# Slots, load order and the first split of w_out in a fused attention, mixture and feed-forward kernel

## The edit

The raw and low parts of w_out move from slots 9 and 10 to 7 and 8, and the high parts from 7 and 8 to 9 and 10. The loads alternate between columns of w_in and rows of w_out, and the wait for the end of the experts' second w1 stands ahead of the third part of w_out. The first `w_high` on ScalarE moves from behind the second half of the experts to between its ReLU and the copy of its second layer. The first `w_low` is cut in two: rows 0 and 1 ahead of the first stacking, rows 2 and 3 in the old place, and TensorE waits for the second piece at its third group of rows.

```diff
--- before.py
+++ after.py
@@ -127,9 +127,9 @@
         w_sb = {p: wslot(f"{p[0]}_{p[1]}", slot_of[p], [128, NC, F1] if p[0] == "w1" else [128, F1 // 128, DM])
                 for p in pieces}
         w_in = wslot("w_in", 5, [128, NC, F2])
-        w_raw = [wslot(f"w_raw{i}", 9 + i, [128, 8, DM]) for i in range(2)]
-        w_lo = [wslot(f"w_lo{i}", 9 + i, [128, 8, DM], F32R) for i in range(2)]
-        w_hi = [wslot(f"w_hi{i}", 7 + i, [128, 8, DM], F32R) for i in range(2)]
+        w_raw = [wslot(f"w_raw{i}", 7 + i, [128, 8, DM]) for i in range(2)]
+        w_lo = [wslot(f"w_lo{i}", 7 + i, [128, 8, DM], F32R) for i in range(2)]
+        w_hi = [wslot(f"w_hi{i}", 9 + i, [128, 8, DM], F32R) for i in range(2)]
         h_hi = [wslot(f"h_hi{i}", i, [128, 16, 256], F32R) for i in range(2)]
         h_lo = [wslot(f"h_lo{i}", 2 + i, [128, 16, 256], F32R) for i in range(2)]
         g_stack = at("g_stack", [96, F2], F32R, slot0 + 4 * WS)
@@ -186,8 +186,8 @@
             rows = slice(4 * (i % 2), 4 * (i % 2) + 4)
             return w_hi[i // 2][:, rows, :], w_lo[i // 2][:, rows, :], w_raw[i // 2][:, rows, :]
 
-        def w_low(eng, i):
-            hi, lo, raw = w_part(i)
+        def w_low(eng, i, rows):
+            hi, lo, raw = (part[:, rows, :] for part in w_part(i))
             eng.wait_ge(s_whi, i + 1)
             eng.tensor_tensor(lo, raw, hi.bitcast(F32), ALU.subtract).then_inc(s_wlo[i], 1)
 
@@ -268,14 +268,11 @@
                 cols = slice(512 * f, 512 * f + 512)
                 sp.dma_start(w_in[:, :, cols], t["w_in"][:, cols].rearrange("(c p) f -> p c f", p=128)).then_inc(l_win[f], 16)
 
-            in_cols(0)
-            in_cols(1)
-            sp.wait_ge(s_h1, 4)
-            out_rows(0)
-            for i in range(1, 4):
+            for i in range(4):
+                in_cols(i)
+                if i == 2:
+                    sp.wait_ge(s_h1, 4)
                 out_rows(i)
-                if i < 3:
-                    in_cols(i + 1)
             for n in range(NT):
                 sp.wait_ge(s_ys, n + 1)
                 sp.dma_start(t["y"][128 * n:128 * n + 128, :], y_sb[n % 4][:]).then_inc(y_done[n % 4], 16)
@@ -590,8 +587,8 @@
                 for f in range(16):
                     if f % 2 == 0:
                         pe.wait_ge(s_hlo, 8 * k + f // 2 + 1)
-                    if k == 0 and f % 4 == 0:
-                        pe.wait_ge(s_wlo[f // 4], 1)
+                    if k == 0 and (f % 4 == 0 or f == 2):
+                        pe.wait_ge(s_wlo[f // 4], 2 if f == 2 else 1)
                     for m in range(w // 128):
                         n = 2 * k + m
                         y = bank[YB[n % 4]]
@@ -694,6 +691,8 @@
             for hf in range(2):
                 relu_h(hf, 0)
                 relu_h(hf, 1)
+                if hf:
+                    w_high(0)
                 act.wait_ge(s_o, hf + 1)
                 act.wait_ge(s_hT, 2 * hf + 2)
                 act.copy(h_sb[:, 0:DM], bank[5][:]).then_inc(s_os, 1)
@@ -705,7 +704,6 @@
                     ins = act.copy(g_stack[0:32, cols], g4[f % 2][32 * i:32 * i + 32, 0, :])
                 ins.then_inc(s_gsa, 1)
 
-            w_high(0)
             g_first(0)
             for j in range(NUP):
                 w = chunks[j // 8][1]
@@ -926,6 +924,7 @@
             dve.tensor_tensor(dst[32:64], src[32:64], dst.bitcast(F32)[32:64], ALU.subtract).then_inc(s_cst, 1)
             turned_h(1)
             turned_o(1)
+            w_low(dve, 0, slice(0, 2))
 
             def g_last(f):
                 dve.wait_ge(s_g, f + 1)
@@ -956,7 +955,7 @@
                 if j in (2, 4, 6):
                     g_last(j // 2)
                 if j in (0, 2, 4, 6):
-                    w_low(dve, j // 2)
+                    w_low(dve, j // 2, slice(0, 4) if j else slice(2, 4))
                 if k >= 2 and i == 0:
                     dve.wait_ge(s_y, 2 * (k - 2) + 2)
                 hi = ap(h_hi[k % 2], 512 * i, [(256, 2), (1, w)])
```

## The computation

```python
x = attn_out.transpose(0, 2, 1, 3).reshape(2304, 512)
logits = x @ phi                                # phi: 512 x 32 (8 experts of 4 slots)
slot_input = softmax(logits, axis=0).T @ x
for e in range(8):                              # w1: 512 x 1024, w2: 1024 x 512
    slot_out[e] = np.maximum(slot_input[e] @ w1[e], 0.0) @ w2[e]
x2 = softmax(logits, axis=1) @ slot_out
h = np.maximum(x2 @ w_in, 0.0)                  # w_in: 512 x 2048
y = h * h @ w_out                               # w_out: 2048 x 512
```

## The kernel as it stood

| | before |
|---|---|
| runs, us | 426.15, 427.23, 432.2 |
| median, us | 427.23 |
| profiled execution: its own time, us | 427.75 |
| its span, us | 425.9 |
| mean granted TensorE clock | 0.958 |
| TensorE matmul busy, us (share) | 365.6 (86%) |
| VectorE busy, us (share) | 198.4 (47%) |
| ScalarE busy, us (share) | 178.7 (42%) |
| chain that ended last, largest share | TensorE 70% |

### Its profile

How to read it: one execution, slowest core, us unless ns; L and a number is a source line. 1 busy time by engine, 2 the same in 40 slices (tenths; PEclk the granted TensorE clock), 3 DMA queues, 4 the chain that set the end, 5 groups by cost and what they waited for, 6 DMA issues and landing times.

```text
span 425.9 us, 10587 instructions
## 1 busy us (share of the span) xinstructions
PE 365.6 (86%) x4502; PEld 273.7 (64%) x4517; DVE 198.4 (47%) x431; ACT 178.7 (42%) x511; POOL 17.2 (4%) x37
## 2 busy tenths in 40 slices
PE   2598777886677578999399899999999999999997
PEld 1376465564454453334377788888888888888885
DVE  0267555564464545431486653534435353443433
ACT  0696546454654210101467534344443434444332
POOL 1100100000010000000111000000000000000000
PEclk9899999998999957999889999999999999999999
DMA  8939968795975895999950010000101010000102
GB/s 272 414 127 345 380 251 280 295 372 181 337 254 189 274 378 227 391 391 386 386 216 2 0 51 0 25 26 0 50 2 49 2 50 0 26 25 6 46 0 75
DMA packets 27519, 72.19 MB, mean 170 GB/s; under 512 B 2256, under 2 KB 2512, under 8 KB 27472
## 3 DMA queue, kind: packets, MB, share of 16 engines
q1 hardware_dynamic: 27472, 71.51, 45.5%
HBM read 67.04 MB, written 4.46 MB: 168 GB/s over the span
## 4 chain that ended last, share of the span: by engine, by line
PE 70%; DMA 8%; issue 7%; DVE 6%; SPq 5%; ACT 4%; ACTq 0%; DVEq 0%
PE bank L603 13%; PE bank L604 13%; PE bank L605 13%; PE bank L316 4%; PE bank L326 4%; PE bank L579 4%; PE bank L340 4%; SPq L243 3%; DMA w_raw<-w_out 3%; DMA q_sb<-qT 3%; PE bank L492 2%; PE bank L392 2%; ACT w_hi L692 2%; DVE w_lo L192 2%; PE bank L310 2%
## 5 line engine op out<-in xcount | busy, mean ns | idle before, releaser
L603 PE MATMUL bank<-w_hi,h_hi 128*128 128x512 f32 x272 | 107.8, 396 | 1.6 <-DVE h_lo L968 1.6
L604 PE MATMUL bank<-w_lo,h_hi 128*128 128x512 f32 x272 | 106.7, 392 | 0.0
L605 PE MATMUL bank<-w_hi,h_lo 128*128 128x512 f32 x272 | 106.4, 391 | 0.0
L718 ACT ACTIVATE relu_sb<-bank 128x512 f32<-128x512 f32 (+1 forms) x72 | 41.3, 573 | 106.3 <-PE bank L579 106.3
L966 DVE CAST h_hi<-sq_sb 128x512 fp32r<-128x512 f32 (+1 forms) x72 | 29.6, 412 | 102.4 <-ACT sq_sb L722 102.4
L603 PEld LDWEIGHTS bank<-w_hi,h_hi 128*128 128x128 f32 x272 | 51.4, 189 | 11.0 <-DVE h_lo L968 2.5
L605 PEld LDWEIGHTS bank<-w_hi,h_lo 128*128 128x128 f32 x272 | 51.3, 189 | 11.2
L604 PEld LDWEIGHTS bank<-w_lo,h_hi 128*128 128x128 f32 x272 | 51.7, 190 | 8.0
L968 DVE TENSOR_TENSOR h_lo<-sq_sb,h_hi 128x512 fp32r<-128x512 f32 (+1 forms) x72 | 47.7, 663 | 2.5
L623 ACT ACTIVATE p_sb<-bank,stat 128x128 f32<-128x128 f32 x128 | 45.9, 391 | 0.0
L722 ACT ACTIVATE sq_sb<-relu_sb 128x512 f32<-128x512 f32 (+1 forms) x72 | 43.8, 608 | 2.9 <-DVE h_lo L968 0.6
(11 more groups left out here) (133 smaller groups left out, 343.2 us busy)
## 6 DMA issues: line engine op xcount, KB each, us to landing
w<-w SPq DMA_DIRECT2D x11, 2048.0 KB, 12.7
v_sb<-v SPq DMA_DIRECT2D x16, 896.0 KB, 7.0
w<-w SPq DMA_DIRECT2D x20, 512.0 KB, 11.4
k_sb<-kT SPq DMA_DIRECT2D x16, 336.0 KB, 7.2
y<-y_sb SPq DMA_DIRECT2D x17, 256.0 KB, 2.0
q_sb<-qT SPq DMA_DIRECT2D x16, 256.0 KB, 6.4
w_in<-w_in SPq DMA_DIRECT2D x4, 1024.0 KB, 14.2
w_raw<-w_out SPq DMA_DIRECT2D x4, 1024.0 KB, 14.5
```

Source lines behind the costliest of these rows:

```text
L603: pe.matmul(y[:], hh, wh, start=(f == 0), stop=False, skip_group_check=True)
L604: pe.matmul(y[:], hh, wl, start=False, stop=False, skip_group_check=True)
L605: ins = pe.matmul(y[:], hl, wh, start=False, stop=(f == 15), skip_group_check=True)
L718: act.activation(relu_sb[j % 2][:, 0:2 * w], bank[4 + j % 3][:, 0:2 * w], ACT.Relu).then_inc(s_relu, 1)
```

## On the chip

Slower: a run takes 1.2% more time than it did.

Six runs of the changed kernel lie between 427.40 and 436.18 us with a median of 431.33 us; six of the kernel before on the same occasions have a median of 426.69 us. The ratio is 1.0125, with a 95% interval of 1.0069 to 1.0182. The kernel became slower, by 2.9 to 7.8 us, and by less than 2%. Measured again later (twelve runs against 35 of the kernel before), the same change gave 427.75 against 425.95 us, a ratio of 1.0034 with an interval of 0.9992 to 1.0076.

The account below looks back on a forecast made before the run. TensorE was taken to bound the kernel, so that the start or clock of the last product's first matmuls sets the end. The terms 0.6 + 1.3 - 1.0, about 0.8 us slower, gave 428.0 us, between 425.8 and 430.2.

Parts of the forecast that it names:

- The copy later by 4.2 us, the up product by 0.6 us at an unchanged clock: From raw part 0 landing near 204.8: copy not before 206.7, 4.2 us later; first up product near 211.3, 0.6 later.
- About 1.3 us from the low clock: Turning and first gating product, behind the new idle gap: if at the low clock, some 1.3 us come onto the chain.
- The rival, that the clock holds through the gap: TensorE's clock holds, early rows of the last product run at full speed: end near 426.2 us; no separate chance given.
- About 1 us given back by a faster start of the last product: First matmuls of the last product, with the idle time now lying earlier: they run faster and give about 1 us back.
- the prediction's opening premise: TensorE nearly always busy outside 202 to 216 us; only start or clock of last product's first matmuls moves the end.

## Afterwards

### Why the prediction was right in most of its steps and wrong in its time

**What the change does.** Moving the first split of w_out ahead of ScalarE's copy of the experts' result makes the copy wait for a transfer. This is the cause of what the change costs, 1.9 us: from the experts' last matmuls (counted from the first one of the second layer's second half) to the end it takes 230.75 and 230.99 us before and 232.77 and 232.74 us after, in two traces of each kernel. With that move alone made in the kernel before, the same stretch took 236.3 us and the runs were slower by 1.2% (0.65 to 1.75%); with only the new slots and the loads in turns, without the move and without the cut low part, it took 228.0 us and the runs were faster by 0.6% (0.1 to 1.1%). The Trainium skill, in "Perfetto Trace Analysis", section "Tensor Engine Instruction (MATMUL, LD_WEIGHTS)", says that ScalarE, VectorE and GpSimd take their instructions strictly in order; the trace agrees, since the copy, whose input was ready at 206.5 us, started at 210.72 us behind a split that waited until 208.91.

**The copy later by 4.2 us, the up product by 0.6 us at an unchanged clock: right.** The prediction had the raw part land 2.7 us earlier and the copy 4.2 us later. Measured were 2.7 and 4.2 us. The late copy leaves TensorE idle for 4.8 us before it turns (transposes) the experts' result; with this gap filled by extra matmuls, so that the clock stayed up there, the first matmul of the last product came 0.4 to 0.7 us later than in the two traces of the kernel before.

**About 1.3 us from the low clock: right.** The prediction gave this as a condition and took it into the sum. In the changed kernel the granted clock was 0.50 from 212 to 218 us, the turning took 1.11 us in place of 0.66 and the first gating product 1.94 in place of 1.08; filling the gap with matmuls took 1.3 us off the stretch. The rival, that the clock holds through the gap, did not happen; the 426.2 us given for it come out of the prediction's terms only if the 0.6 us of the later copy are left out. The Trainium skill, in "TensorE: Matmul & The Clock Gate", section "What's actually happening", tells of two levels of the array's clock, 2.4 and 1.2 GHz, and no other; the 0.50 of this stretch is the lower one.

**About 1 us given back by a faster start of the last product: this step failed.** It rests on the prediction's opening premise, that TensorE is busy nearly all the time before and after this stretch, so that the start or the clock of the last product's first matmuls moves the end. The early matmuls of the last product did run faster: the full level was back 1.3 us after the first of them, against 2.6 us before (1.9 in the second trace before), and TensorE reached the third gating product 6.7 us after it instead of 7.3 (7.1). But from the first matmul to the end it was 211.9 us in both kernels. In the first chunk the last product is fed by ScalarE and VectorE, which split the remaining parts of w_out, stack g and split h; for its first 23.6 us the chain that ended last runs almost wholly through these two engines in both kernels, and not through TensorE. Two pieces of this stretch of the chain (start, length, what), the last split of w_out on ScalarE and its low part on VectorE, in the kernel before and in the changed one:

```profile
232.22 1.92 ACT w_hi L692
234.17 2.29 DVE w_lo L192
```

```profile
238.30 1.92 ACT w_hi L689
240.24 2.29 DVE w_lo L192
```

So TensorE's 0.6 us (0.4 against the second trace) only became waiting. The waits for VectorE's part of h (timelines of TensorE, the kernel before first) end at the same time after the first matmul of the last product, which starts at 213.97 us before and at 220.04 us after: 15.76 and 23.61 us before, 15.77 and 23.61 us after.

```profile
229.73 0.50 PE L603 MATMUL bank<-w_hi,h_hi 128*128 128x512 f32 x1 [0.16 <-DVE h_lo L968]
...
237.58 0.50 PE L603 MATMUL bank<-w_hi,h_hi 128*128 128x512 f32 x1 [1.20 <-DVE h_lo L968]
```

```profile
235.81 0.50 PE L600 MATMUL bank<-w_hi,h_hi 128*128 128x512 f32 x1 [0.41 <-DVE h_lo L967]
...
243.65 0.50 PE L600 MATMUL bank<-w_hi,h_hi 128*128 128x512 f32 x1 [1.18 <-DVE h_lo L967]
```

So the sum was 0.6 + 1.3 = 1.9 us and not 0.8. A gain on an engine that waits again a few us later was counted as a gain of the kernel.

**The time, 428.0 us forecast and 431.33 us measured, above the range.** Of the 3.3 us, 1.1 are the step above, and they alone would have left the time inside the range. By the traces, the rest does not lie where the change acts. In the profiled pair 4.0 of the 6.1 us lie ahead of it, in the attention stage, where both kernels do the same work in the same order (3.96 us of it had gathered by 87 us), and in a second trace of the unedited changed kernel they were gone (the experts' last layer began at 194.9 us, against 195.1 before). The start of that layer moved between 189.3 and 199.2 us in eight traces, and between 189.3 and 195.1 us in the two of the kernel before alone. The first measurement's 1.25% (0.69 to 1.82%) thus holds some 0.45% that the change does, and a remainder that did not repeat: the second, with twelve runs against 35, gave 0.34% (-0.08 to 0.76%). The range of the prediction was drawn around a sum of local terms, 2.2 us to each side, while single runs of one and the same kernel spread from 421.1 to 432.6 us; it had to be wider. Why the attention stage varies so much was not settled.

### What to carry to other kernels

An instruction that waits for a transfer belongs behind everything on its engine that other engines are waiting for; when it stands ahead, the blocked instruction is late by the landing plus the time of the one ahead, minus the moment at which it was ready itself, here (counted from the experts' last matmuls) a landing at 9.75 us, 1.9 us of split and a copy ready at 7.4 us: 9.75 + 1.9 - 7.4 = 4.2 us, whatever the transfer gained. Measure parts of such a change apart: here the new slots and loads alone were worth about 2.8 us, and the two moves that came with them (the split ahead of the copy, and half of the first low part ahead of the stacking) cost about 4.8. A high busy share does not say that an engine sets the pace: the chain that ended last does. Time that one engine gains counts only up to its next wait, and where runs of a kernel spread by several us, compare stretches between marks in the traces, not only medians.

### What the runs showed of the hardware beyond that

- TensorE's granted clock fell where the engine hadn't been idle for long: in the kernel with the filled gap it ran at the full level through 4.56 us of matmuls, a turning of 0.66 and a gating product of 1.08 us, idled 2.00 us, and the second gating product already took the 1.94 us of the low level (granted clock 0.97 from 202 to 208 us, 0.50 from 208 to 214).
- A low clock at the start of the last product cost nothing where it lasted 1.3 to 3.2 us into it (211.9 us from its first matmul to the end in seven traces, also with the gap filled, where it was the 3.2 us), and about 0.9 us where it lasted 5.3 us (212.8 us to the end, in the kernel before with only the split moved ahead of the copy). In that kernel the chain that ended last runs through TensorE from the first matmul of the last product, not through ScalarE and VectorE.
- The same 1 MB transfer, at the same place in its queue, landed 14.15 to 14.23 us after its issue in four traces and 15.52 us in another.
